# Turning token tiles with VectorE and small transfers in place of TensorE transposes, and the order of steps in the first ticks

### Which function is being tuned?

```python
def _attn_ref(q, k, v):
    scores = scale * np.matmul(q_c, k_c.transpose(0, 1, 2, 4, 3))
    scores = scores - np.max(scores, axis=-1, keepdims=True)
    attn = np.exp(scores)
    attn = attn / (np.sum(attn, axis=-1, keepdims=True) + 1e-09)
    out = np.matmul(attn, v_c)
    return out.reshape(B, H, S, D).astype(np.float32)

def _moe_ref(x, w_in, w_spatial, b_spatial, w_out):
    h = np.maximum(x @ w_in, 0.0)
    u, v = (h[..., :d_ff // 2], h[..., d_ff // 2:])
    v_n = (v - mean(v)) / np.sqrt(var(v) + 1e-06)
    v_s = np.einsum('ts,bsd->btd', w_spatial, v_n) + b_spatial[None, :, None]
    return ((u * v_s) @ w_out).astype(np.float32)

def _moe2_ref(x, U, V, w_ch1, w_ch2):
    xt = x.transpose(0, 2, 1)
    h = xt @ U @ V
    u = x + h.transpose(0, 2, 1)
    ch = np.maximum(u @ w_ch1, 0.0) @ w_ch2
    return (u + ch).astype(np.float32)
```

### What was edited?

For blocks 1 to 8 (32 of the 36 tiles) `turn_u` leaves TensorE and ScalarE. VectorE turns each 32x32 square of the tile in place of its own into one of two buffers `u_blocks`, right behind `add_lr`; then 16 transfers, each of 32 partitions x 512 bytes, move the blocks to their places in `raw`, issued by SyncE ahead of the store of u. `raw` has a new layout, so the combines and splits read it in runs of 32 elements. The low-rank matmul waits for the add of the tile before, no longer for a copy. The items of blocks 1 to 8 wait for all four tiles' transfers. In the first ticks the order of the steps becomes scores, values, norm, split. Left out of the diff are the semaphores, the callers of the new steps on ScalarE and VectorE, and the rest of the changed views.

```diff
--- before.py
+++ after.py
@@ -63,6 +63,8 @@
     at = k - 3 if attention else k
     stages = [(v, "split", at - 2), (attention, "scores", k), (v, "norm", at - 1), (attention, "values", k - 2),
               (attention, "exp", k), (attention, "normalise", k), (v, "v", at), (attention, "turn", k - 1)]
+    if attention and v:
+        stages = [stages[n] for n in (1, 3, 4, 2, 0, 5, 6, 7)]
     return [(stage, t) for wanted, stage, t in stages if wanted and 0 <= t < T]
 
 
@@ -188,9 +190,7 @@
     if nxt is not None and s < 2:
         t = 4 * nxt + 2 * s
         at("r1", "lr", t)
-        at("r3", "turn_u", t)
         at("b", "lr", t + 1)
-        at("c", "turn_u", t + 1)
     z = Z_BLOCKS.get(b)
     if z:
         for place, n in {0: [("c", 0)], 1: [("r1", 1), ("c", 2)], 2: [("r1", 3), ("b", 4)], 3: [("r1", 5), ("a", 6), ("c", 7)]}[s]:
@@ -216,14 +216,10 @@
     if s == 0 and b < NB:
         extra[0].append(("item", (b, T4)))
     if nxt is not None:
-        if s < 2:
-            t = 4 * nxt + 2 * s
-            extra[2].append(("turn_u", t))
-            extra[3].append(("turn_u", t + 1))
-        elif s == 2:
+        if s == 2:
             extra[0].append(("item", (nxt, B11)))
             extra[2].append(("item", (nxt, T2)))
-        else:
+        elif s == 3:
             extra[2] += [("item", (nxt, T3)), ("item", (nxt, B22)), ("item", (nxt, B21))]
             extra[3].append(("item", (nxt, T1)))
     z = Z_BLOCKS.get(b)
@@ -273,8 +269,8 @@
     if nxt is not None:
         if s < 2:
             t = 4 * nxt + 2 * s
-            early.append(("lr", t))
-            before.append(("lr", t + 1))
+            early += [("lr", t), ("turn_u", t)]
+            before += [("lr", t + 1), ("turn_u", t + 1)]
         elif s == 2:
             before += [("combine", (nxt, 0)), ("combine", (nxt, 1)), ("combine", (nxt, 2)), ("item", (nxt, B11))]
         else:
@@ -402,7 +398,7 @@
         c2_raw = put("c2_raw", [P, 8, 2, DM], F32, end["z_sb"])
         u_items = put("u_items", [P, 10, 2, 2, NW], F32R, end["c2"])
         assert place["u_items"] + 16 * NW <= place["vg_h"] and end["u_items"] <= place["ws_h"]
-        raw = put("raw", [P, KC, 2 * NW], F32, place["ws_h"])
+        raw = put("raw", [P, 4, 4, KC, HB], F32, place["ws_h"])
         partial = put("partial", [P, 4, DM], F32, place["ws_h"])
         t1_sb = put("t1_sb", [P, 2, NW], F32, end["raw"])
         t2_sb = put("t2_sb", [P, 2, NW], F32, end["t1_sb"])
@@ -411,7 +407,8 @@
         hid = put("hid", [P, 2, 4, NW], F32R, end["xu"])
         prods = put("prods", [P, 8, NW], F32, end["hid"])
         o_sb = put("o_sb", [P, 4, DM], F32, end["prods"])
-        assert end["o_sb"] <= end["y_sb"]
+        u_blocks = [put("u_blocks0", [P, 4, KC, HB], F32, end["o_sb"]), put("u_blocks1", [P, 4, KC, HB], F32, place["blocks"])]
+        assert end["u_blocks0"] <= end["y_sb"]
         zx_h = put("zx_h", [P, 3, DM], F32R, place["qk_in"])
         zx_l = put("zx_l", [P, 3, DM], F32R, end["zx_h"])
         zx_raw = put("zx_raw", [P, 3, DM], F32, place["zx_l"])
@@ -451,10 +448,18 @@
                 return late_items[:, n]
             return u_items[:, 6 + n]
 
+        def quarter(c, j):
+
+            return raw[:, 2 * j:2 * j + 2, :, 2 * c:2 * c + 2].rearrange("p j r c i -> p c (j r) i")
+
+        def by_32(a):
+
+            return a.rearrange("p c (x i) -> p c x i", i=HB)
+
         def source(e):
 
-            return {B11: raw[:, 0:2, 0:NW], B21: raw[:, 2:4, 0:NW], B22: raw[:, 2:4, NW:2 * NW], T3: raw[:, 0:2, NW:2 * NW],
-                    T1: t1_sb[:], T2: t2_sb[:], T4: t2_sb[:]}[e]
+            return {B11: quarter(0, 0), B21: quarter(1, 0), B22: quarter(1, 1), T3: quarter(0, 1),
+                    T1: by_32(t1_sb[:]), T2: by_32(t2_sb[:]), T4: by_32(t2_sb[:])}[e]
 
         def c2_pair(tensor, n, part):
 
...
@@ -580,13 +586,25 @@
 
             def load_x2(b, j):
                 if b:
-                    sp.wait_ge(turned, 4 * (b - 1) + j + 1)
+                    if b == 1:
+                        sp.wait_ge(turned, j + 1)
+                    else:
+                        sp.wait_ge(u_blocked, 4 * (b - 2) + j + 1)
                     sp.wait_ge(u_stored[j], 16 * b)
                 sp.dma_start(xu[:, j], x2_d[(4 * b + j) // T, (4 * b + j) % T]).then_inc(xu_landed[j], 16)
 
             def store_u(b, j):
                 sp.wait_ge(u_ready, 4 * b + j + 1)
                 sp.dma_start(u_d[4 * b + j], xu[:, j]).then_inc(u_stored[j], 16)
+
+            def move_u(b, j):
+
+                sp.wait_ge(u_blocked, 4 * (b - 1) + j + 1)
+                if j == 0:
+                    sp.wait_ge(item_lo, ITEMS * b)
+                for r in range(4):
+                    for c in range(4):
+                        sp.dma_start(raw[c * HB:(c + 1) * HB, j, r], u_blocks[j % 2][r * HB:(r + 1) * HB, c]).then_inc(u_moved[j], 16)
 
             def store_item(b, e):
                 sp.wait_ge(item_lo, ITEMS * b + e + 1)
@@ -647,11 +665,13 @@
                     for n in {0: [3], 1: [4], 2: [6, 7], 3: [8]}[s]:
                         load_z(z, n)
                 if nxt is not None and s < 2:
+                    move_u(nxt, 2 * s)
                     store_u(nxt, 2 * s)
                 if z and s == 1:
                     load_z(z, 5)
                 if nxt is not None:
                     if s < 2:
+                        move_u(nxt, 2 * s + 1)
                         store_u(nxt, 2 * s + 1)
                         if nxt + 1 < NB:
                             load_x2(nxt + 1, 2 * s)
...
@@ -929,17 +949,19 @@
 
             def turn_u(t):
                 act.wait_ge(turned, t + 1)
-                if t >= 4:
-                    act.wait_ge(item_lo, ITEMS * (t // 4))
-                nc.scalar.copy(raw[:, :, t % 4 * P:(t % 4 + 1) * P],
-                               ps[:, 6].rearrange("p (c n) -> p c n", c=KC)).then_inc(turned_out, 1)
+                nc.scalar.copy(raw[:, t].rearrange("p r c i -> p c r i"),
+                               ps[:, 6].rearrange("p (c r i) -> p c r i", c=KC, r=4)).then_inc(turned_out, 1)
 
             def item_step(b, e):
                 if b == 0 and e != B11:
                     act.wait_ge(y_done, T * PAIRS)
                 if e in (B11, T2, B21):
                     if e == B11:
-                        act.wait_ge(turned_out, 4 * b + 4)
+                        if b == 0:
+                            act.wait_ge(turned_out, 4)
+                        else:
+                            for n in range(4):
+                                act.wait_ge(u_moved[n], 256 * b)
                     if b >= 2:
                         act.wait_ge(round_done, 16 * (b - 1))
                         act.wait_ge(item_stored[e], 16 * (b - 1))
@@ -948,7 +970,7 @@
                     act.wait_ge(item_stored[e], 16 * b)
                 if e in (T1, T2, T3, T4):
                     act.wait_ge(combined, 4 * b + [T1, T2, T3, T4].index(e) + 1)
-                nc.scalar.copy(item(b, e)[:, 0], source(e)).then_inc(item_hi, 1)
+                nc.scalar.copy(by_32(item(b, e)[:, 0]), source(e)).then_inc(item_hi, 1)
 
             def drain(n):
                 b, j = n // 4, n % 4
...
@@ -1159,25 +1183,39 @@
                 bank = 4 + t % 2 if t < 4 else 6
                 nc.vector.tensor_tensor(xu[:, t % 4], ps[:, bank], xu[:, t % 4], ALU.add).then_inc(u_ready, 1)
 
+            def turn_u(t):
+
+                dve.wait_ge(u_ready, t + 1)
+                if t == 4:
+                    for n in range(3):
+                        dve.wait_ge(y_last_stored[n], 16 * T // 3)
+                if t >= 6:
+                    dve.wait_ge(u_moved[(t - 2) % 4], 256 * ((t - 2) // 4))
+                nc.vector.transpose(u_blocks[t % 2][:].rearrange("p b c i -> p c b i"),
+                                    xu[:, t % 4].rearrange("p (c b k) -> p c b k", c=KC, b=4)).then_inc(u_blocked, 1)
+
             def combine(b, n):
-                dve.wait_ge(turned_out, 4 * b + 4)
+                if b == 0:
+                    dve.wait_ge(turned_out, 4)
+                else:
+                    for j in range(4):
+                        dve.wait_ge(u_moved[j], 256 * b)
                 if n == 0:
                     if b:
                         dve.wait_ge(item_lo, ITEMS * b)
-                    nc.vector.tensor_tensor(t1_sb[:], raw[:, 0:2, NW:2 * NW], raw[:, 0:2, 0:NW], ALU.subtract).then_inc(combined, 1)
+                    nc.vector.tensor_tensor(by_32(t1_sb[:]), quarter(0, 1), quarter(0, 0), ALU.subtract).then_inc(combined, 1)
...
@@ -1405,7 +1445,10 @@
                 pe.wait_ge(z_ready, 2 * m + (1 if t < KC else 2))
                 if n >= 4:
                     bank = 6
-                    pe.wait_ge(turned_out, n)
+                    if n == 4:
+                        pe.wait_ge(turned_out, 4)
+                    else:
+                        pe.wait_ge(u_ready, n)
                 else:
                     bank = 4 + n % 2
```

(20 more changed lines are left out.)

### Where does the old version spend its time?

The page is one execution under the profiler, slowest core; times in us unless marked ns, Lnnn a source line. Parts: engine busy times, 40 slices in busy tenths (PEclk is TensorE's granted clock), DMA queues, the critical chain, the costliest instruction groups (busy, mean ns, idle before and its releaser), DMA issues.

```text
span 1305.6 us, 25094 instructions
## 1 busy us (share of the span) xinstructions
PE 1282.5 (98%) x9684; PEld 1149.0 (88%) x9684; DVE 711.3 (54%) x1240; ACT 598.7 (46%) x1255; POOL 253.4 (19%) x333
## 2 busy tenths in 40 slices
PE   6999999999999999999999999999999999999998
PEld 5899789889978987888898899999989999989987
DVE  6858547844864557845646544444734444334434
ACT  4545535634563346545555544445533333333332
POOL 5403111210311255300000000005910011101110
PEclk9999999999999999999999999999999999999999
DMA  9233403421340457436445425336732554245521
GB/s 315 72 98 87 142 1 90 127 76 41 88 128 1 122 168 275 154 130 217 172 139 209 159 106 194 154 124 223 258 111 106 205 210 155 100 165 210 204 88 48
DMA packets 107964, 185.11 MB, mean 142 GB/s; under 512 B 46864, under 2 KB 55184, under 8 KB 107600
## 3 DMA queue, kind: packets, MB, share of 16 engines
q1 hardware_dynamic: 97056, 148.19, 33.6%
q0 software_dynamic: 10800, 35.40, 7.4%
HBM read 112.77 MB, written 70.78 MB: 141 GB/s over the span
## 4 chain that ended last, share of the span: by engine, by line
PE 84%; DVE 7%; ACT 4%; issue 3%; DMA 1%; POOL 1%; SPq 0%; DVEq 0%; ACTq 0%
PE ps L1253 18%; PE ps L1254 17%; PE ps L1255 17%; PE ps L1437 9%; PE ps L1436 9%; PE ps L1435 9%; PE ps L1426 1%; DMA qk_in<-in_qkv 1%; DVE vg_l L1119 1%; DVE p_sb L1060 1%; ACT pt_sb L823 1%; DVE ssum L1054 1%; PE ps L1270 1%; DVE ssum L1056 1%; PE ps L1297 1%
## 5 line engine op out<-in xcount | busy, mean ns | idle before, releaser
L1435 PE MATMUL ps<-u_items,c1w 128*128 128x256 f32 x848 | 240.4, 284 | 1.2 <-POOL c1w L749 1.2
L1437 PE MATMUL ps<-u_items,c1w 128*128 128x256 f32 x848 | 240.4, 284 | 0.0
L1436 PE MATMUL ps<-u_items,c1w 128*128 128x256 f32 x848 | 240.3, 283 | 0.0
L1253 PE MATMUL ps<-c,hid 128*128 128x512 f32 x576 | 228.9, 397 | 0.0
L1254 PE MATMUL ps<-c,hid 128*128 128x512 f32 x576 | 227.3, 395 | 0.0
L1255 PE MATMUL ps<-c,hid 128*128 128x512 f32 x576 | 224.5, 390 | 0.0
L1188 DVE TENSOR_TENSOR prods<-prods 128x512 f32<-128x512 f32 x72 | 51.7, 719 | 267.5 <-ACT prods L993 267.5
L1435 PEld LDWEIGHTS ps<-u_items,c1w 128*128 128x128 f32 x848 | 162.2, 191 | 11.8 <-POOL c1w L749 1.6
L1436 PEld LDWEIGHTS ps<-u_items,c1w 128*128 128x128 f32 x848 | 162.2, 191 | 9.2
L1437 PEld LDWEIGHTS ps<-u_items,c1w 128*128 128x128 f32 x848 | 162.2, 191 | 0.0
L1255 PEld LDWEIGHTS ps<-c,hid 128*128 128x128 f32 x576 | 108.3, 188 | 24.9
(11 more groups left out here) (148 smaller groups left out, 2822.8 us busy)
## 6 DMA issues: line engine op xcount, KB each, us to landing
items_d<-u_items SPq DMA_DIRECT2D x63, 512.0 KB, 3.4
u_items<-items_d SPq DMA_DIRECT2D x43, 512.0 KB, 8.8
qk_in<-in_qkv SPq DMA_DIRECT2D x36, 512.0 KB, 3.9
late_items<-items_d SPq DMA_DIRECT2D x20, 512.0 KB, 12.3
zx_raw<-x SPq DMA_DIRECT2D x36, 256.0 KB, 3.1
xu<-x SPq DMA_DIRECT2D x36, 256.0 KB, 3.0
u_d<-xu SPq DMA_DIRECT2D x36, 256.0 KB, 3.0
part_d<-o_sb POOLq DMA_DIRECT2D x36, 256.0 KB, 2.8
```

The costliest lines, as they stand in the source:

```text
L1253: nc.tensor.matmul(outs, lh, rh, start=first, stop=False)
L1435: nc.tensor.matmul(o, hi, u[:, 0, c], start=first and c == 0, stop=False, skip_group_check=True)
L1436: nc.tensor.matmul(o, hi, u[:, 1, c], start=False, stop=False, skip_group_check=True)
L1437: last = nc.tensor.matmul(o, lo, u[:, 0, c], start=False, stop=stop and c == 1, skip_group_check=True)
```

### How long did it take before?

| what | value |
|---|---|
| time, median of 3 (lowest to highest) | 1306.21 us (1306.13 to 1307.22) |
| the profiled execution's own time | 1307.23 us |
| its span | 1305.6 us |
| TensorE busy | 1282.5 us, 98% |
| VectorE, ScalarE, GpSimd busy | 711.3, 598.7, 253.4 us |
| granted TensorE clock | 0.99 to 1.00 in every slice |
| chain that ended last | PE 84%, DVE 7%, ACT 4%, issue 3% |
| TensorE transposes of u (L1426) | 144, in 36 tiles, from 480.2 to 850.2 us |
| copies of the turned tiles (L934, ScalarE) | 36, median 590 ns |
| 32x32 turn of a 128x512 tile (L1065, VectorE, attention) | 711 ns |
| store of u (u_d<-xu), median from issue to landing | 3.0 us |

### What was predicted before the run?

TensorE was taken to bound pass 0 of the feed-forward network. 1306.2 - 14.4 (transposes) - 1.2 (first ticks) = 1290.6 us; with half a microsecond for small new waits, the forecast was 1291.0 us, within 1286 to 1302.

### Did it help?

The kernel now needs 16.5% more time.

| | before | after |
|---|---|---|
| time, median of 5 | 1306.54 us | 1521.45 us |
| ratio, 95% interval | | 1.1647 (1.1631 to 1.1662) |
| span of the profiled execution | 1305.6 us | 1519.5 us |
| TensorE busy | 1282.5 us | 1306.7 us |
| span less TensorE busy | 23.1 us | 212.8 us |

The kernel is 16.5% slower. TensorE has 128 matmul records fewer (9556 in place of 9684) and is yet busy for 24.2 us longer, and it stands still for 189.7 us more. The page shows where. Part 2 cuts the span in 40 slices of 38 us; PE is busy tenths, PEclk the granted clock in tenths. Part 4 is the chain that ended last.

The account below looks back on a forecast made before the run.

Parts of the forecast that it names:

- What leaves TensorE: Feed-forward pass 0: each of 32 transposed tiles costs TensorE 0.45 us, so removing them saves 14.4 us.
- What the first ticks give: First ticks: TensorE waits 3.3 us for the attention output's low part; the new order wins back about 1.2 us.
- What VectorE takes on: VectorE takes on a turn of about 0.71 us a tile, with room at half its time busy.
- That the moves fit behind the last add: After the last turn: 16 issues, each at most a third of 0.43 us, plus 3.0 us landing fit within 5.9 us.
- The rival: Issues at 0.43 us each: last move 4.0 us late, TensorE's evictions held 32 us over 8 blocks, 1322.6 us; slower 0.08.

### Why the kernel became slower, and where the prediction failed

The forecast was 1291.0 us, faster than before; measured were 1521.45 us. The main cause: a transfer occupies the issuing queue for a time that hardly depends on its size, 591 ns on the median and 0.63 us from start to start in a row, and the change puts 16 of them on one queue for each of 32 tiles. That is 10.0 us a tile and 40 us for the four tiles of a block. They become ready in two slots of about 11 us and are wanted at the start of the third. ScalarE waited 152.7 us in 8 times for them, VectorE 147.2 us, and TensorE 132.7 us for the evictions behind ScalarE's wait. With the same bytes in one transfer a tile, all else kept (the blocks then stay on their own partitions), the kernel took 1291.92 us in place of 1521.45.

Point by point:

- **What leaves TensorE: right.** The forecast was 0.45 us a tile, 14.4 us in all. Between the kernel with the new order alone and the one with a single transfer a tile, TensorE's busy time fell from 1280.9 to 1266.6 us, 14.3 us, and its idle time stayed (23.9 and 23.6 us). The medians are 12.45 us apart (1304.37 and 1291.92); the traced execution of the order alone was 2.1 us above its median, so the traces do not tell which part of the 14.3 us is the transposes alone.
- **What the first ticks give: right in kind, near in size.** The waits of the first ticks were forecast to give back 1.2 us; alone the new order gave 1.6 us (0.4 to 2.7), and four of the five waits were gone. That those waits are the whole of it is not shown.
- **What VectorE takes on: right.** About 0.71 us a tile were forecast for the turn; it took 711 ns, and with one transfer a tile no wait of TensorE for VectorE in pass 0 came to more than 2.4 us in all.
- **That the moves fit behind the last add: wrong, and this step decided the outcome.** The prediction reasoned that a whole tile's store occupies the queue for 0.43 us, that a move has a sixteenth of the bytes, and that at a third of the cost 16 issues and a landing take 5.3 us, which fits in the 5.9 us from the last turn to the first item. But the issue does not shrink with the bytes. It was 471 ns for a tile of 256 KB when each move stood alone between other transfers, 602 for 64 KB and 591 for 16 KB when moves were back to back. So 16 issues took 10.0 us, not a third of 6.9. The prediction also counted one tile: the last tile's moves found the queue still busy with those of the three tiles before it.
- **The rival was the right mechanism, priced far too low.** With each issue at the full 0.43 us it held a late last move to cost 4.0 us in each of 8 blocks, 32 us, which gave 1322.6 us. The kernel lost 229.5 us against one transfer a tile, 28.7 us a block. The rival looked at the last tile alone; in truth the four tiles stand in line in one queue, with the stores and loads between them. Of the 229.3 us between the two spans, 189.2 are more idle time of TensorE (212.8 against 23.6) and 40.1 more busy time for the same matmuls, at a granted clock of 0.79 to 0.88 in the hundred-microsecond stretches of pass 0 between 600 and 1100 us, where it had been 1.00. Right behind one of the waits, in which TensorE had stood still for 15.3 us, the clock read 0.50 (706 to 709 us), the lower of its two levels, and a product of the first layer took 0.58 us that takes 0.28 us at the full clock. With one transfer a tile the clock read 1.00 through pass 0, so these 40 us are a price of the stalls.
- **A second coupling was missed.** Two buffers hold the turned tiles, so VectorE's turn of a tile waits for the moves of the tile two before: 114.5 us in 16 times. VectorE's other work then comes late, and TensorE waited 44.1 us for the low parts of the hidden layer (24.6 + 19.5) and 16.1 us in the low-rank step. These waits go with the moves: they are gone or small with one transfer a tile.

The number that would have helped stood in the trace of the kernel before. The loads of v carry 64 KB each and took as long to issue as the moves later did; the 256 KB loads of x took 333 ns (SyncE's queue, ns min/median/max):

```profile
L533 SPq DMA_DIRECT2D v_in<-in_qkv x108: 598/599/1397, 66.4 to 370.6; - x108
```

```profile
L585 SPq DMA_DIRECT2D xu<-x x36: 328/333/634, 471.5 to 805.4; - x36
```

A quarter of the bytes, nearly twice the time: that the issue time goes by the bytes was refuted there. What does set it, between 0.33 and 0.60 us, no run here isolates.

The Trainium skill, page "DMA: Bandwidth & Descriptors", section "Rules for kernel authors", tells one to coalesce many small transfers, since below 64 KB one pays mostly overhead. The runs agree: with 16 transfers of 16 KB a tile the kernel took 229.5 us more than with one of 256 KB. The same page, section "Issuing engines are not separate DMA queues", says that issuing from several engines saves only the time of the sequencer, "which is usually small relative to the DMA itself". Here it was not small: one issue took 0.6 us where a move landed 1.8 us after it on the median, but the landings overlap and the issues of one queue do not, so 16 issues took 10.0 us, and a second issuing engine took 141 us off the time.

What stays open: no run tried more buffers for the turned tiles, and none moved the wait for the first item behind the evictions on ScalarE. So the shares of ScalarE's wait and VectorE's wait in the loss are known from the trace alone. The kernels with one and with four transfers a tile keep the blocks on their own partitions; that the way between partitions is not the cause rests on the landing of 1.8 us and on the 141 us that a second issuing engine took off with that way kept.

### What carries over to other kernels?

Price a plan of many small transfers by the number of issues on one queue, not by bytes: take the issue time from a row with transfers back to back, multiply by all that the queue must issue in the window, stores and loads between them included, and hold it against the time until the first reader. A trade that takes 0.45 us off a full engine is lost if it puts 10 us on a queue that another engine waits for in program order. When the bound engine gets holes, count also what its clock loses in them.

### What did the runs show of the hardware?

- The issue time of a transfer on SyncE's queue was nearly the same from 16 KB (591 ns) to 64 KB (602 ns) within SBUF, moves back to back; 471 ns for 256 KB with one move at a time between other transfers. Back to back the starts of the 16 KB moves were 0.63 us apart. On GpSimd's queue the same 16 KB moves started about 0.49 us apart (8 in 3.94 us).
- The store of u, 256 KB and 427 ns on the median before, took 581 ns in the change, where it stood in a row of moves, and 590 ns with one move right in front of it: there a transfer of 256 KB took as long to issue as one of 16 KB.
- Behind a hole of 15.3 us TensorE's granted clock read 0.50 (706 to 709 us), the lower of its two levels (1.2 and 2.4 GHz); in the hundred-microsecond stretches with the holes it averaged 0.79 to 0.88.
- Moving 512-byte runs between partitions was not slow in itself: a 16 KB move (12 of 16 go to another group of 32 partitions) landed 1.8 us after its issue on the median, a 256 KB copy in one transfer, each partition to itself, 3.1 us.
